# Token numbers of the experts' rows summed in PSUM instead of scattered to memory, and the stores of attention's weighted rows moved from SyncE's queue to ScalarE's

## The diff under test

The table of token numbers is built in PSUM: GpSimd makes for each tile two small matrices of marks (the place's low part as a one-hot row, and the token's number by expert and by the place's high part), and one matmul a tile adds them up; the lists in memory, their clearing and the loads from them are gone. VectorE turns the sums into an id_table in SBUF, from which GpSimd copies each pass's picks. ScalarE's queue stores a tile's weighted rows right behind their weighting. Besides:

- one decay table is loaded, and GpSimd makes the other five from it; the constants come in two parts, and the first tile's scores don't wait for them
- a tile's load is one transfer (the first: two); expert units are loaded behind tiles 4, 6 and 11, and the fourth after the gather
- the pass table is built in VectorE's first pass, between its steps; engines that need only the number of passes wait for class_done
- the last marks, the placing of rows and the first splits are in another order, the two halves of the first rows are signalled apart, and waits for mid_done and out_done are laid out anew
- TensorE's first two dense steps are in the branch of the passes; the last four dense steps run bank by bank

```diff
 @block.sync
             for t in range(TILES):
+                if t == 1:
+                    sp.wait_ge(qk0_in, 16)
                 load_tile(t)
-                if t >= 6:
-                    store_rows(t - 6)
-                if t in (5, 7, 9):
-                    u = (5, 7, 9).index(t)
-                    load_unit(u, experts[0, u, :, :])
-            for u in range(3, UNITS):
-                load_unit(u, experts[0, u, :, :])
-            for t in range(TILES - 6, LATE):
-                store_rows(t)
-            sp.wait_ge(filed, 16 * LATE)
-            load_picks(0)
-            for t in range(LATE, TILES):
-                store_rows(t)
-            sp.wait_ge(filed, 16 * TILES)
+                if t in (4, 6):
+                    load_unit(t // 2 - 2, experts[0, t // 2 - 2, :, :])
+            load_unit(2, experts[0, 2, :, :])
+            sp.wait_ge(rows_in[1], 16)
+            load_unit(3, experts[0, 3, :, :])
             sp.wait_ge(table_done, 1)
...
 @block.gpsimd
+            def decay_table(c0):
+                if c0 == 1:
+                    pool.wait_ge(decay_in, 16)
+                step = ct[:, C_STEP + c0 * DC:C_STEP + (c0 + 1) * DC]
+                nc.gpsimd.tensor_tensor(decay_of(c0).rearrange("p (c n) -> p c n", c=DC),
+                                        decay_of(0).rearrange("p (c n) -> p c n", c=DC),
+                                        step.unsqueeze(2).to_broadcast([PART, DC, PART]), ALU.mult
+                                        ).then_inc(decay_done, 1)
-            def file_tokens(t):
-                pool.wait_ge(routed, t + 1)
-                pool.indirect_dma_start(expert_ids, bass.IndirectOffsetOnAxis(ap=row_at[:, t:t + 1], axis=0),
-                                        token_u[:, t:t + 1], None).then_inc(filed, 16)
+            def mark_places(t):
+                pool.wait_ge(routed, t + 1)
...
+                if t >= 2:
+                    pool.wait_ge(ids_done, t - 1)
+                at = pos[:, t:t + 1]
+                link(nc.gpsimd.tensor_scalar(part_of[:], at, -(PART - 1) / 2, 1 / PART, ALU.add, ALU.mult))
+                link(nc.gpsimd.tensor_scalar(rounded[:], part_of[:], ROUND, None, ALU.add))
+                nc.gpsimd.tensor_scalar(below[:], rounded[:], -ROUND, -float(PART), ALU.add, ALU.mult)
+                link(nc.gpsimd.tensor_scalar(whole[:], ct[:, C_PLACE:C_PLACE + TILES], rounded[:, 0:1], None,
+                                             ALU.is_equal))
+                pair = ct[:, C_PAIR + 2 * t:C_PAIR + 2 * t + 2]
+                link(nc.gpsimd.tensor_tensor(token_at[:], whole[:].unsqueeze(2).to_broadcast([PART, TILES, 2]),
+                                             pair.unsqueeze(1).to_broadcast([PART, TILES, 2]), ALU.mult))
+                nc.gpsimd.tensor_scalar(low_mark[:, t % 2, :], columns_sb[:, 0:PART], below[:, 0:1], at,
+                                        ALU.subtract, ALU.is_equal).then_inc(marked, 1)
+                shape = [PART, EXPERTS, 2 * TILES]
+                nc.gpsimd.tensor_tensor(by_expert[:, t % 2, :, :], onehot[:, t, :].unsqueeze(2).to_broadcast(shape),
+                                        token_at[:].rearrange("p a n -> p (a n)").unsqueeze(1).to_broadcast(shape),
+                                        ALU.mult).then_inc(marked, 1)
             for t in range(TILES):
+                if t == TILES - 1:
+                    mark_places(t - 3)
                 decay_values(t)
+                if t < 3:
+                    for c0 in ((1, 2), (3,), (4, 5))[t]:
+                        decay_table(c0)
+                elif t < TILES - 1:
+                    mark_places(t - 3)
...
             with pool.Fori(0, n_pass) as p:
+                pool.wait_ge(table_done, 1)
+                at = pool.value_load(table[0:1, bass.ds(p + 1, 1), 1], min_val=0, max_val=PLACES)
+                pool.wait_ge(id_table_done, 1)
+                pool.wait_ge(half_done, 2 * p + 2)
+                nc.gpsimd.tensor_copy(pick[:], id_table[:, bass.ds(at, WIDE // PART)]).then_inc(pick_copied, 1)
+                pool.wait_ge(pick_copied, p + 1)
...
 @block.scalar
             for t in range(TILES):
-                if TILES - AHEAD <= t < TILES - 1:
-                    split_hi(t - TILES + AHEAD, 16)
...
+                if t >= 2:
+                    store_rows(t - 2)
+                if TILES - 1 - AHEAD <= t < TILES - 1:
+                    split_hi(t - TILES + 1 + AHEAD, 16)
...
 @block.vector  (after place_rows(TILES - 1) and class_done)
+            clear_tails(up_ps)
+            split_lo(0, 1)
+            split_lo(1, 2)
             split_xT(0, 0)
             split_xT(0, 1)
+            fill_ids()
...
+            clear_tails(acc_ps).then_inc(acc_read, 4)
+            split_lo(2, 3)
...
+            expert_pass(0, (sum_up, find_passes, fill_table, sort_places))
...
 @block.tensor
+            def place_ids(t):
+                pe.wait_ge(marked, 2 * t + 2)
+                if t == CHUNKS // 2:
+                    pe.wait_ge(state_cleared, 1)
+                if t == LATE:
+                    pe.wait_ge(pick0_done, 1)
+                mm(ids_ps, low_mark[:, t % 2, :], by_expert[:, t % 2, :, :].rearrange("p e a -> p (e a)"), start=False,
+                   stop=True, skip_group_check=True).then_inc(ids_done, 1)
...
                 if t >= 2:
                     transpose_x(t - 2)
+                if t >= 3:
+                    place_ids(t - 3)
...
-            for g in range(DENSE):
-                if g + EARLY < DENSE:
-                    up2(g + EARLY)
-                down2(g)
+            for g in range(DENSE - LAST):
+                up2(g + EARLY)
+                down2(g)
+            for g in range(DENSE - LAST + EARLY, DENSE):
+                up2(g)
+            for j in range(BLOCK // PART):
+                for g in range(DENSE - LAST, DENSE):
+                    down2(g, [j])
```

More of the change, by code:

```diff
@@ L46 @@
 EARLY = 2
+LAST = 4
+LATER = 3
 RING = 8
@@ L66 @@
 C_WIDTH = C_TOKEN + TILES
-C_COLS = C_WIDTH + len(NARROW)
-NO_TOKEN = 65536
+C_PAIR = C_WIDTH + len(NARROW)
+C_PLACE = C_PAIR + 2 * TILES
+C_COLS = C_PLACE + TILES
+ABSENT = 4096
+ROUND = 3.0 * 2 ** 22
+PLACES = EXPERTS * TILES
 def constants():
@@ L85, in constants @@
         np.tile(NARROW, (PART, 1)),
+        np.stack([np.tile(np.arange(TILES) - ABSENT // PART, (PART, 1)), np.tile(p[:, None], (1, TILES))],
+                 axis=2).reshape(PART, -1),
+        np.tile(ROUND + np.arange(TILES), (PART, 1)),
     ]
@@ L92, in decays @@
     gamma = 1.0 - 2.0 ** (-5.0 - np.arange(HEADS, dtype=np.float64))
[L93 to L96, removed]
+    by_head = gamma.reshape(DC, 2).T[:, :, None] ** (np.arange(PART) + 1.0) / np.sqrt(HD)
+    return np.repeat(by_head, HD, axis=0).reshape(PART, DM).astype(np.float32)
 def tiled(q, k, v):
@@ L237, in build @@
         rows_cleared = sem("rows_cleared")
-        no_ids_set = sem("no_ids_set")
-        no_ids_out = sem("no_ids_out")
         rows_out = [sem(f"rows_out{i}") for i in range(4)]
         columns_in = sem("columns_in")
-        decay_in = [sem(f"decay_in{i}") for i in range(CHUNKS)]
-        picks_in = sem("picks_in")
-        picks_turn = sem("picks_turn")
+        decay_in = sem("decay_in")
+        decay_done = sem("decay_done")
+        masks_in = sem("masks_in")
+        pick_copied = sem("pick_copied")
         gather_turn = sem("gather_turn")
-        qk_in = [sem(f"qk_in{i}") for i in range(LOADS)]
-        kv_in = [sem(f"kv_in{i}") for i in range(LOADS)]
+        qk0_in = sem("qk0_in")
+        tile_done = [sem(f"tile_done{i}") for i in range(LOADS)]
+        marked = sem("marked")
+        places = sem("places")
+        ids_done = sem("ids_done")
+        id_table_done = sem("id_table_done")
+        state_cleared = sem("state_cleared")
+        pick0_done = sem("pick0_done")
         v_dec_done = sem("v_dec_done")
@@ L307, in load_tile @@
                     sp.wait_ge(y_done, t - LOADS + 1)
[L308 to L312, removed]
+                if t == 0:
+                    sp.dma_start(tile_in[:, 0, 0:2, :].rearrange("p s n -> p (s n)"), qkv[0, :, 0:2 * DM]
+                                 ).then_inc(qk0_in, 16)
+                    sp.dma_start(tile_in[:, 0, 2:4, :].rearrange("p s n -> p (s n)"), qkv[0, :, 2 * DM:4 * DM]
+                                 ).then_inc(tile_done[0], 16)
+                else:
+                    sp.dma_start(tile_in[:, t % LOADS, :, :].rearrange("p s n -> p (s n)"), qkv[t, :, :]
+                                 ).then_inc(tile_done[t % LOADS], 16)
             def load_unit(slot, unit):
@@ L375, in _, with link @@
         def _(pool):
-            nc.gpsimd.memset(no_ids[:], NO_TOKEN).then_inc(no_ids_set, 1)
+            count = [0]
+            def link(ins):
+                count[0] += 1
+                ins.then_inc(places, 1)
+                pool.wait_ge(places, count[0])
             nc.gpsimd.memset(rows[:], 0.0).then_inc(rows_cleared, 1)
```

(137 more changed lines are left out.)

230 lines of the change are left out of this document (125 added, 105 removed).

## The program it belongs to

```python
state = np.zeros((B, H, D, D), dtype=np.float32)            # B, H, S, D = 2, 8, 768, 64
for t in range(S):
    state = gamma[None, :, None, None] * state + np.einsum('bhd,bhe->bhde', k[:, :, t], v[:, :, t])
    y[:, :, t] = scale * np.einsum('bhd,bhde->bhe', q[:, :, t], state)
x = y.transpose(0, 2, 1, 3).reshape(B * S, H * D)
logits = x @ w_gate
expert_idx = np.argmax(logits, axis=1)                       # gate_w: softmax value of that expert
for i in range(N):                                           # pos: the token's rank in its expert
    e = expert_idx[i]
    if counts[e] < capacity:
        disp[e, counts[e]] = x[i]
        pos[i] = counts[e]
        counts[e] += 1
h = np.maximum(np.einsum('ecd,edf->ecf', disp, w1), 0.0)
y = np.einsum('ecf,efd->ecd', h, w2)                         # out[i] = gate_w[i] * y[expert, pos]
h = out @ w_in
return (h * (1.0 / (1.0 + np.exp(-h)))) @ w_out
```

## Where the time went without the edit

| what | value |
|---|---|
| time, median of 3 runs | 546.56 us (545.24 to 546.64) |
| the profiled execution: its own time / its span | 544.14 us / 542.0 us |
| TensorE busy | 509.1 us (94%) |
| VectorE, ScalarE, GpSimd busy | 306.2, 239.9, 101.3 us |
| TensorE's share of the chain that ended last | 88% |
| mean granted clock of TensorE | 0.978 |
| moved by DMA | 83.51 MB, mean 154 GB/s |

### Its profile

The page is one execution under the profiler, slowest core; times in us unless marked ns, Lnnn a source line. Parts: engine busy times, 40 slices in busy tenths (PEclk is TensorE's granted clock), DMA queues, the critical chain, the costliest instruction groups (busy, mean ns, idle before and its releaser), DMA issues.

```text
span 542.0 us, 9236 instructions
## 1 busy us (share of the span) xinstructions
PE 509.1 (94%) x3340; PEld 444.6 (82%) x3340; DVE 306.2 (56%) x586; ACT 239.9 (44%) x431; POOL 101.3 (19%) x95
## 2 busy tenths in 40 slices
PE   4978887999999999999899999999999999999993
PEld 3857666999999999999778888888888888888882
DVE  2785866686877767867563534454343535444320
ACT  1323522665675665666643434353333435343220
POOL 3314332140430412403381000021000003000002
PEclk9997987999999999999999999999999999999997
DMA  8999941947638557476385232234322235200002
GB/s 299 306 213 350 274 174 36 341 136 281 205 134 299 190 185 261 162 259 231 113 143 91 79 119 114 77 117 128 145 77 77 79 119 192 78 1 0 1 0 77
DMA packets 20796, 83.51 MB, mean 154 GB/s; under 512 B 6334, under 2 KB 6590, under 8 KB 13600
## 3 DMA queue, kind: packets, MB, share of 16 engines
q1 hardware_dynamic: 16560, 76.04, 43.0%
q0 software_dynamic: 3248, 6.69, 3.3%
q10 hardware_dynamic: 960, 0.39, 0.3%
HBM read 78.00 MB, written 6.35 MB: 156 GB/s over the span
## 4 chain that ended last, share of the span: by engine, by line
PE 88%; DVE 4%; DMA 3%; issue 3%; POOL 1%; POOLq 0%; ACT 0%; DVEq 0%
PE up_ps L960 14%; PE up_ps L962 14%; PE up_ps L961 14%; PE acc_ps L967 10%; PE acc_ps L961 8%; PE acc_ps L960 8%; PE acc_ps L962 8%; PE acc_ps L968 5%; DMA tile_in<-qkv 2%; PE sc_ps L824 2%; PE y_ps L861 1%; PE tp_ps L954 1%; DMA ct<-consts 1%; PE y_ps L838 1%; PE st_ps L853 1%
## 5 line engine op out<-in xcount | busy, mean ns | idle before, releaser
L671 DVE TENSOR_TENSOR w_lo<-stage,w_hi 128x1024 fp32r<-128x1024 f32 x112 | 142.9, 1282 | 0.1
L504 ACT CAST w_hi<-stage 128x1024 fp32r<-128x1024 f32 x112 | 115.8, 1041 | 0.0
L803 DVE TENSOR_TENSOR act_out<-up_ps,act_out 128x512 f32<-128x512 f32 x48 | 33.2, 692 | 143.5 <-ACT act_out L576 143.5
L576 ACT ACTIVATE act_out<-up_ps 128x512 f32<-128x512 f32 x48 | 28.7, 598 | 159.7 <-PE up_ps L962 159.7
L967 PE MATMUL acc_ps<-h_two,w_hi 128*128 128x432 f32 x256 | 82.5, 374 | 0.0
L960 PE MATMUL up_ps<-mid_hi,w_lo 128*128 128x512 f32 x192 | 75.8, 395 | 2.3 <-issue 1.9
L962 PE MATMUL up_ps<-mid_hi,w_hi 128*128 128x512 f32 x192 | 75.7, 394 | 0.0
L961 PE MATMUL up_ps<-mid_lo,w_hi 128*128 128x512 f32 x192 | 75.7, 394 | 0.0
L961 PE MATMUL acc_ps<-w_lo,h_two 128*128 128x512 f32 x192 | 75.3, 392 | 0.0
L960 PE MATMUL acc_ps<-w_hi,h_two 128*128 128x512 f32 x192 | 74.9, 390 | 0.0
L960 PE MATMUL up_ps<-x_two,w_lo 128*128 128x216 f32 x256 | 72.0, 281 | 2.9 <-DVE x_two L748 2.9
(11 more groups left out here) (126 smaller groups left out, 706.7 us busy)
## 6 DMA issues: line engine op xcount, KB each, us to landing
stage<-experts SPq DMA_DIRECT2D x32, 1024.0 KB, 5.7
stage<-dense SPq DMA_DIRECT2D x24, 1024.0 KB, 4.8
tile_in<-qkv SPq DMA_DIRECT2D x24, 512.0 KB, 10.0
token_rows<-x_wt SPq DMA_DIRECT2D x12, 256.0 KB, 11.5
out_sb<-decay SPq DMA_DIRECT2D x4, 256.0 KB, 7.9
act_out<-decay SPq DMA_DIRECT2D x2, 256.0 KB, 7.1
rows<-token_rows,pick POOLq DMA_INDIRECT x18, 5.8
ct<-consts ACTq DMA_DIRECT2D x1, 240.5 KB, 5.9
```

Source lines behind the costliest of these rows:

```text
L504: nc.scalar.copy(w_hi[:, ring, :, :], src).then_inc(hi_done, 1)
L576: nc.scalar.activation(act_out[:, g % 2, :], up_ps[:, g % 2, :], ACT.Sigmoid).then_inc(sig_done, 1)
L671: nc.vector.tensor_tensor(w_lo[:, ring, :, :], src, w_hi[:, ring, :, :].bitcast(F32), ALU.subtract).then_inc(lo_done, 1)
L803: nc.vector.tensor_tensor(act_out[:, g % 2, :], up_ps[:, g % 2, :], act_out[:, g % 2, :], ALU.mult).then_inc(silu_done, 1)
```

## Forecast, written ahead of the run

Attention was taken as bound by TensorE and transfers together. Gains of 8 (attention), 3 (behind it), 1 (exit) and 3 (end), less 1 given back in the first pass, make 14 us: 546.6 becomes 532.6 us, range 527 to 540.

## On the chip

The edit saved 1.0% of the run time.

| | time, median (range) | ratio to the kernel before, 95% interval |
|---|---|---|
| first comparison: before | 546.6 us (545.24 to 547.16) | |
| first comparison: after | 540.73 us (539.92 to 541.7) | 0.9897 [0.9872, 0.9922] |
| second comparison, with the last experiments: before | 540.99 us (538.3 to 544.86) | |
| second comparison: after | 540.91 us (538.28 to 543.06) | 0.9986 [0.995, 1.0022] |

In the comparison that the prediction was made for, the kernel became 5.9 us faster; forecast were 14 us, to 532.6. The second comparison belongs to the experiments: there the kernel after takes the same time as ever, and the kernel before has come down to it.

The account below looks back on a forecast made before the run.

Parts of the forecast that it names:

- Attention: Attention's twelve tiles: decay tables, scatters and expert weights taken from the transfers, about 2.3 MB at 274 GB/s; gain 8 us.
- The working by TensorE's pace: Attention: a start near 5 us and twelve tiles of 4.6 us end near 62 to 65 us, before near 73.
- Behind attention: From attention's end to the first expert product: of 8.6 us waiting for x_two, about 5.5 us stay; gain 3 us.
- The give-back in the first pass: First expert pass: the table work inside it crowds VectorE; loss 1 us.
- Exit to the dense steps: At the pass loop's exit: two dense steps moved ahead of it, and relaxed waits; gain 1 us.
- The end: Last dense steps: banks finished one after another leave a single scatter, 4 us less with 1 us of stall; gain 3 us.
- The strongest way to the other side: Attention: GpSimd's marks take over 6 us a tile, hold TensorE's values, end near 550 us; slower by over 0.3%: chance 0.03.

Follow-up runs that it names:

- the last experiments: Three runs together on another chip: the kernel before unchanged (540.99 us), the kernel after unchanged (540.91 us), the kernel before without its twelve scatters (534.58 us).
- two close variants: The kernel after with stores back on SyncE's queue, 540.0 us; the kernel after with the first expert's four units loaded as before, 539.66 us.
- Three more traces with the table inside: The kernel after run again unchanged (540.91 us), with stores on SyncE's queue (540.0 us), and with expert units loaded as before (539.66 us).

## Looking back

### Why the prediction was wrong

The main cause of the measured outcome is two effects of nearly one size. Leaving out the scatters of token numbers gains some 6 us, nearly all of it in attention: taken away alone from the kernel before, they moved its time from 540.99 to 534.58 us (a ratio of 0.9875, interval 0.9816 to 0.9935), and its first expert product from 87.02 to 80.06 us. Building the pass table inside the first pass loses over 6 us again: with it put back ahead of the pass, and nothing else changed, the new kernel took 533.45 us. With it inside, two close variants took 540.0 and 539.66 us on the same chip, and the new kernel itself 540.73 and 540.91 us on others. The forecast had attention's gain about right in sum and the loss at 1 us.

**Attention, forecast at 8 us, measured at 6.1.** The last tile's scores start at 61.48 us and not at 67.56. So the size was near, but the reason that carried it was wrong. I had counted bytes: 1.3 MB of decay tables and 1 MB of weights out of the way, 8 us at 274 GB/s. The scatters, twelve times 128 numbers of 4 bytes, I had listed without a price, since they are a few kilobytes. They were what cost the time. Without them, and with all the bytes of before still loaded, the last tile's scores start at 57.80 us, even earlier than in the new kernel. With the expert weights' old order put back, the new kernel took 539.66 us, and with the stores put back on SyncE's queue 540.0 us: neither had a share that these runs show. That the decay tables had none wasn't tried by itself, but the kernel that still loads all six is the earliest of all. The working by TensorE's pace missed too: twelve tiles of 4.6 us from a start near 5 us end at 60.2 us and not at the 62 to 65 that were named, and they ended near 66, 4.7 us behind the last scores. The start was right (5.53 us), and from the third tile's scores on the pace was 4.7 us; the first two tiles took 7.5 and 6.2 us, with a wait of 1.83 us for a load. What made the opening slow wasn't tried. The row that showed it before the change was the throughput beside the share: DMA engines busy for the whole stretch from 30 to 42 us, and only 231 GB/s moved, where the stretch from 7 to 30 us had 310.

The Trainium skill, "DMA: Bandwidth & Descriptors", Specifications, gives 512 bytes as the least size for full rate and says that below it the engine reads, modifies and writes. It is in line with the scatters being dear, but no run here varied their size, and the page doesn't price what they do to other queues' transfers; that is what these traces measured. By what mechanism a scatter slows the loads beside it stays open.

**Behind attention, forecast at 3 us, measured at 1.0.** From the last tile's scores to the first expert product it is 21.54 us before and 20.58 after. The table's work is gone from there, as predicted, but something took its place that the forecast left out: TensorE may not leave for the pass before it has added the last tile's marks, which GpSimd finishes at 80.03 us. The product then comes 1.72 us behind that last sum, time in which TensorE waited for nothing that the profile shows; before, the wait for the split rows (x_two) was the last to end there. GpSimd was late for a reason of its own. Its timeline in the new kernel, first an undisturbed tile's first operation, then two of the last tile:

```profile
71.50 0.19 POOL L416 TENSOR_SCALAR part_of<-pos 128x1 f32<-128x1 f32 x1
...
75.18 1.40 POOL L416 TENSOR_SCALAR part_of<-pos 128x1 f32<-128x1 f32 x1 [0.79 <-PE st_ps L1011]
76.67 1.08 POOL L417 TENSOR_SCALAR rounded<-part_of 128x1 f32<-128x1 f32 x1
```

and VectorE's, at that time:

```profile
75.34 2.34 DVE L740 TENSOR_TENSOR w_lo<-stage,w_hi 128x1024 fp32r<-128x1024 f32 x2
```

An operation on one column takes 1.40 us and the next 1.08, in place of 0.19 and 0.24, while VectorE runs its two weight splits of 1.17 us each, which read two operands from SBUF. The Trainium skill, "SBUF — State Buffer", in "SBUF: two separate sides", says that GpSimd and a VectorE operation with two SBUF inputs take a shared pair of ports in turn, each for its whole instruction; the trace agrees, with 2.05 us lost by two operations.

**The give-back in the first pass, forecast at 1 us, measured at 8.8.** This is the step that failed. I asked what VectorE's extra work would do to the hidden values, and these cost as much as forecast: TensorE waited 1.0 us for one of them, and before for none. I didn't ask who waits for the table. Two do: GpSimd, for the gather of the second pass's rows, and SyncE, for the second expert's weights. With the table inside the pass its end moved from 86.4 to 93.6 us, although attention ended 6 us sooner. The gather was issued at 95.92 and 97.34 us, and TensorE got its halves at 103.63 and 105.33, beside the second expert's weights, which had waited for the same event. TensorE stood 6.0 us for it, and then ran at the lower clock: it was granted 0.61 from 102 to 106 us and 0.54 from 106 to 110. From the first expert product to the second pass's transposes the three traces have, in us:

| kernel | length | TensorE busy | it waits for gathered rows | for hidden values |
|---|---|---|---|---|
| old | 38.81 | 38.81 | 0 | 0 |
| new | 47.62 | 40.61 | 6.0 | 1.0 |
| new, table ahead of the pass | 42.17 | 39.49 | 0 | 2.7 |

Three more traces with the table inside have lengths of 47.59, 47.79 and 45.35 us. By the traces above, the table's place accounts for 5.4 of the 8.8 us in this stage. The other 3.4 stay with the table ahead: 2.7 us are waits for hidden values, 0.7 us a longer busy time for the same products. No run here takes them away, so what causes them stays open. How the loss divides between the gather and the weights wasn't separated: ScalarE's wait for the weights ended at 102.65 us, TensorE's last one for the rows at 105.33.

**Exit to the dense steps, forecast at 1 us, measured at 2.0.** From the transposes in the last pass to the first dense product: 256.89 to 266.05 us before, 258.28 to 265.40 after. A wait of 1.88 us that the profile calls issue is gone there; another 0.4 us were gained in the passes ahead of it.

**The end, forecast at 3 us, measured at 2.4.** From the first dense product to the end of the span it is 275.95 us before and 273.5 after; the last scatter that the chain shows is issued right behind the last copy.

The terms as measured close the sum: 6.1 + 1.0 - 8.8 + 2.4 for the later passes and the exit gives, unrounded, 0.65 us by the dense steps (266.05 against 265.40), and 2.4 at the end makes the 3.1 us between the two spans, 542.0 and 538.9. The timed difference was 5.9 us, because before's median lay 2.5 us above its own profiled run.

**How much the change is worth.** The new kernel took 540.73 and 540.91 us in two comparisons. The old one took 546.6 us in the first comparison, 540.85 and 540.99 us in two others; against the last of these the new kernel is 0.9986 times as long, interval 0.995 to 1.0022, so that there no gain shows. The old kernel's 32 runs in those two went from 537.65 to 544.96 us, none as slow as the four of the first (545.24 to 547.16). The part that moved is attention with its scatters: two traces of it, alike to 0.2 us in each later stage, have the last scores at 67.56 and at 65.48 us. Two traces cover 2 of the 5.6 us between the medians; what makes up the rest stays open, since no profile shows it.

The strongest way to the other side, as it was put, was GpSimd's marks taking over 6 us a tile. They took about 2.8 us a tile beside the 1.04 us of the decay multiply, and held TensorE up by 1.7 us in all.

### What to carry to other kernels

Where a result (a table, a count) is moved off one engine's path, list everyone who waits for it, the queues that issue transfers included, and follow each to its next need: what the mover gains can be lost by a gather that starts later. Read DMA share and GB/s together: full share with falling throughput means that something small is in the way, and small indirect writes are priced by what they do to the transfers beside them, not by their bytes. And a gain of one per cent that rests on a contended stage should be measured again, on another chip where there is one, before it is believed.

### What the runs showed of the hardware that was not expected

- Twelve scatters of 128 words of 4 bytes lowered the throughput of full DMA engines, from 30 to 42 us, from 392 to 274 GB/s (to 231 in another trace), and put the median landing of a 512 KB load from 7.2 to 9.6 us, of a 1 MB load from 9.1 to 15.0 us.
- A pause of 5.4 and 0.6 us in the first pass cost TensorE more than itself: in the stretch of 4 us in which it ended and in the next, the granted clock was 0.61 and 0.54, and the same products kept TensorE busy for 40.61 us in place of 38.81.
- GpSimd operations on one element per partition took 1.40 and 1.08 us beside VectorE's two-operand splits, and 0.19 and 0.24 us otherwise.
- Where TensorE's program enters the passes or leaves their loop, its next product came 1.7 to 1.9 us behind the last, as issue time or beside another wait (0.45 us with the stores on SyncE's queue); with the first two dense steps moved into the branch of the passes, the gap at the exit was gone. That the branch is its cause is argued from this, not shown.
